# Transfers of a delta-rule attention regrouped and reordered

### What does this kernel compute?

```python
# attention: B, H, S, D = 4, 8, 768, 48; k_n = k / (norm(k) + 1e-6)
for t in range(S):
    y[:, :, t] = einsum('bhd,bhde->bhe', q[:, :, t], state)
    v_old = einsum('bhde,bhd->bhe', state, k_n[:, :, t])
    state += beta[:, :, t] * einsum('bhd,bhe->bhde', k_n[:, :, t], v[:, :, t] - v_old)
x = y.transpose(0, 2, 1, 3).reshape(B * S, H * D)          # 3072 x 384

# mixture: 8 experts, 384 -> 1024 -> 384
noisy = x @ w_gate + log1p(exp(x @ w_noise)) * noise
top2, weight = the two largest of noisy, softmax over the two
x = sum over the two of weight * (relu(x @ w1[e]) @ w2[e])

# dense: 384 -> 2048 -> 384
h = x @ w_in
out = (h * clip(h + 3, 0, 6) / 6) @ w_out
```

### What was edited?

- The halves of the 128 partitions hold batches 0, 1 and 2, 3 instead of 0, 2 and 1, 3. So the keys of a chunk come in two transfers instead of four, and so do the values; beta comes in 8 instead of 16. The queries still take four.
- Both inverses lie in one DRAM image and come back in two transfers of 512 KB instead of four of 256 KB.
- In SyncE's queue the store of the Gram image comes ahead of the load of the values, and the load of the keys stands between the store of the inverses and their loads.
- The gate's weights are loaded early in the prologue (at `c` = -3) instead of at `c` = 0.
- The zeros for the unused rows (3456 KB) go out in up to two pieces of 192 KB per chunk instead of one transfer at `c` = 3.
- On TensorE the logits of the chunk before come ahead of the product of scores and values.

```diff
@@ -141,16 +141,17 @@
 
         banks = [ctx.enter_context(nc.psum_tensor(f"bank{b}", [P, 512], F32)) for b in range(8)]
         XB, YB, TB, GB = (0, 2, 4, 6)
-        kin = [sb(f"kin{i}", [P, BP, H, D]) for i in range(2)]
-        vin = [sb(f"vin{i}", [P, BP, H, D]) for i in range(2)]
+        kin = [sb(f"kin{i}", [P, U, D]) for i in range(2)]
+        vin = [sb(f"vin{i}", [P, U, D]) for i in range(2)]
         qin = [sb(f"qin{i}", [P, H, BP, C]) for i in range(2)]
         kn = [sb(f"kn{i}", [P, H, BP, C]) for i in range(4)]
         kT = [sb(f"kT{i}", [P, H, P]) for i in range(3)]
         qT = [sb(f"qT{i}", [P, H, P]) for i in range(2)]
         KK = [sb(f"KK{i}", [P, U, C]) for i in range(3)]
         PT = [sb(f"PT{i}", [P, U, C]) for i in range(2)]
-        TT = [sb(f"TT{i}", [P, U, C]) for i in range(2)]
-        TN = [sb(f"TN{i}", [P, U, C]) for i in range(2)]
+        inv = [sb(f"inv{i}", [P, 2, U, C]) for i in range(2)]
+        TT = [t[:, 0, :, :] for t in inv]
+        TN = [t[:, 1, :, :] for t in inv]
         G16 = sb("G16", [P, U, C // 2])
         G32 = sb("G32", [P, U, C // 2])
         Vp = sb("Vp", [P, U, D])
...
@@ -175,6 +176,7 @@
         fprod = sb("fprod", [P, BK * BK])
         zero = sb("zero", [P, DM])
         TAIL = (2 * N, ys.shape[0])
+        TAILS = -(-(TAIL[1] - TAIL[0]) // (P * NCH))
         gx = sb("gx", [P, BP, DM])
         rt_bank = sb("rt_bank", [P, 2 * TA * E])
         rt = dict(rt)
...
@@ -267,35 +269,48 @@
         @block.sync
         def _(sp):
             def load(src, dst, c, done):
-                for bp in range(BP):
-                    for half in range(2):
-                        sp.dma_start(dst(bp, rows(half)),
-                                     src[2 * bp + half, :, c * C:(c + 1) * C, :].rearrange("h s d -> s h d")).then_inc(done, 16)
+                for half in range(2):
+                    sp.dma_start(dst[rows(half), :, 0:D],
+                                 src[BP * half:BP * half + BP, :, c * C:(c + 1) * C, :].rearrange("b h s d -> s (b h) d")
+                                 ).then_inc(done, 16)
 
             def load_k(c):
-                load(k, lambda bp, part: kin[c % 2][part, bp, :, :], c, k_in[c % 2])
+                load(k, kin[c % 2], c, k_in[c % 2])
 
             def load_v(c):
-                load(v, lambda bp, part: vin[c % 2][part, bp, :, :], c, v_in[c % 2])
+                load(v, vin[c % 2], c, v_in[c % 2])
 
             def load_q(c):
-                load(q, lambda bp, part: qin[c % 2][part, :, bp, 0:D], c, q_in[c % 2])
-
-            def diagonal(img, blk):
-                return bass.AP(img.tensor, blk * (BK * 2 * U * C + BK), [[C, 2 * U], [2 * U * C, BK], [1, BK]])
+                for half in range(2):
+                    for bp in range(BP):
+                        sp.dma_start(qin[c % 2][rows(half), :, bp, 0:D],
+                                     q[BP * half + bp, :, c * C:(c + 1) * C, :].rearrange("h s d -> s h d")).then_inc(q_in[c % 2], 16)
+
+            def diagonal(img, m, blk):
+                pitch = img.shape[1]
+                return bass.AP(img.tensor, 2 * U * C * m + blk * (BK * pitch + BK), [[C, 2 * U], [pitch, BK], [1, BK]])
 
             def solver_rows(blk):
                 return slice(2 * U * blk, 2 * U * blk + 2 * U)
 
-            def store_image(img, src, done):
+            def gram_out(x):
                 for half in range(2):
-                    sp.dma_start(img[:, U * C * half:U * C * (half + 1)], src[rows(half), :, :].rearrange("p u t -> p (u t)")
-                                 ).then_inc(done, 16)
-
-            def load_image(dst, img, done):
+                    sp.dma_start(img_k[:, U * C * half:U * C * (half + 1)],
+                                 KK[x % 3][rows(half), :, :].rearrange("p u t -> p (u t)")).then_inc(kk_out, 16)
+
+            def gram_blocks_in(x):
+                for blk in range(NBK):
+                    sp.dma_start(Ain[x % 2][solver_rows(blk), :, :], diagonal(img_k, 0, blk)).then_inc(diag_in[x % 2], 16)
+
+            def inverse_out(x):
+                for blk in range(NBK):
+                    sp.dma_start(diagonal(img_i, 0, blk), fs[x % 2][solver_rows(blk), :, :]).then_inc(t_out, 16)
+                    sp.dma_start(diagonal(img_i, 1, blk), fsn[x % 2][solver_rows(blk), :, :]).then_inc(t_out, 16)
+
+            def inverse_in(x):
                 for half in range(2):
-                    sp.dma_start(dst[rows(half), :, :].rearrange("p u t -> p (u t)"), img[:, U * C * half:U * C * (half + 1)]
-                                 ).then_inc(done, 16)
+                    sp.dma_start(inv[x % 2][rows(half), :, :, :].rearrange("p m u t -> p m (u t)"),
+                                 img_i.rearrange("t (m a n) -> a t m n", m=2, a=2)[half]).then_inc(t_in[x % 2], 16)
 
             load_k(0)
             load_k(1)
...
@@ -304,57 +319,59 @@
             load_v(0)
 
             for c in range(FIRST, NCH):
+                x, y = c + 3, c + 2
+                if there(x):
+                    sp.wait_ge(kk_ready, BP * (x + 1))
+                    wait(sp, diag_in[(x - 1) % 2], 16 * NBK * ((x + 1) // 2))
+                    gram_out(x)
                 if c >= 0 and there(c + 2):
                     sp.wait_ge(vp_ready, BP * (c + 1))
                     load_v(c + 2)
-                if there(c + 3):
-                    x = c + 3
-                    sp.wait_ge(kk_ready, BP * (x + 1))
-                    wait(sp, diag_in[(x - 1) % 2], 16 * NBK * ((x + 1) // 2))
-                    store_image(img_k, KK[x % 3], kk_out)
+                if there(x):
                     sp.wait_ge(kk_out, 32 * (x + 1))
                     wait(sp, solved, x - 1)
-                    for blk in range(NBK):
-                        sp.dma_start(Ain[x % 2][solver_rows(blk), :, :], diagonal(img_k, blk)).then_inc(diag_in[x % 2], 16)
-                    if x == 0:
-                        sp.wait_ge(zero_made, 1)
-                        store_image(img_t, PT[0], image_zeroed)
-                        store_image(img_n, PT[0], image_zeroed)
-                        load_q(1)
-                        load_v(1)
-                if there(c + 2):
-                    x = c + 2
-                    sp.wait_ge(solved, x + 1)
-                    if x == 0:
+                    gram_blocks_in(x)
+                if x == 0:
+                    sp.wait_ge(zero_made, 1)
+                    for half in range(2):
+                        for m in range(2):
+                            at = 2 * U * C * m + U * C * half
+                            sp.dma_start(img_i[:, at:at + U * C], PT[0][rows(half), :, :].rearrange("p u t -> p (u t)")
+                                         ).then_inc(image_zeroed, 16)
+                    load_q(1)
+                    load_v(1)
+                    for j in range(JD):
+                        sp.dma_start(rt["wgn"][:, j, 0:E], w_gate[j * P:(j + 1) * P, :]).then_inc(gate_in, 16)
+                        sp.dma_start(rt["wgn"][:, j, E:2 * E], w_noise[j * P:(j + 1) * P, :]).then_inc(gate_in, 16)
+                if there(y):
+                    sp.wait_ge(solved, y + 1)
+                    if y == 0:
                         sp.wait_ge(image_zeroed, 64)
-                    wait(sp, t_in[(x - 1) % 2], 64 * ((x + 1) // 2))
-                    for blk in range(NBK):
-                        sp.dma_start(diagonal(img_t, blk), fs[x % 2][solver_rows(blk), :, :]).then_inc(t_out, 16)
-                        sp.dma_start(diagonal(img_n, blk), fsn[x % 2][solver_rows(blk), :, :]).then_inc(t_out, 16)
-                    if c >= 0:
-                        sp.wait_ge(x0_mm, BP * (c + 1))
-                    sp.wait_ge(t_out, 16 * 2 * NBK * (x + 1))
-                    load_image(TT[x % 2], img_t, t_in[x % 2])
-                    load_image(TN[x % 2], img_n, t_in[x % 2])
+                    wait(sp, t_in[(y - 1) % 2], 32 * ((y + 1) // 2))
+                    inverse_out(y)
                 if there(c + 6) and c + 6 >= 2:
                     sp.wait_ge(kn_ready, c + 5)
                     load_k(c + 6)
+                if there(y):
+                    if c >= 0:
+                        sp.wait_ge(x0_mm, BP * (c + 1))
+                    sp.wait_ge(t_out, 16 * 2 * NBK * (y + 1))
+                    inverse_in(y)
                 if there(c + 4) and c + 4 >= 2:
                     sp.wait_ge(qT_mm, HG * (c + 3))
                     load_q(c + 4)
-                if c == 3:
-                    sp.wait_ge(zero_made, 2)
-                    sp.dma_start(ys[TAIL[0]:TAIL[1], :].rearrange("(r p) d -> p r d", p=P),
-                                 zero[:, :].unsqueeze(1).to_broadcast([P, (TAIL[1] - TAIL[0]) // P, DM])).then_inc(tail_cleared, 16)
                 if c == 0:
-                    for j in range(JD):
-                        sp.dma_start(rt["wgn"][:, j, 0:E], w_gate[j * P:(j + 1) * P, :]).then_inc(gate_in, 16)
```

(48 more changed lines are left out.)

### What does the profiler show before the change?

The page is one execution under the profiler, slowest core; times in us unless marked ns, Lnnn a source line. Parts: engine busy times, 40 slices in busy tenths (PEclk is TensorE's granted clock), DMA queues, the critical chain, the costliest instruction groups (busy, mean ns, idle before and its releaser), DMA issues. The chain is left out here.

```text
span 1445.0 us, 33985 instructions
## 1 busy us (share of the span) xinstructions
PE 1304.3 (90%) x14560; PEld 1239.8 (86%) x14561; DVE 462.8 (32%) x1033; ACT 372.7 (26%) x750; POOL 447.8 (31%) x574
## 2 busy tenths in 40 slices
PE   4887989999950999999999999996799999999998
PEld 3787988889950899999989999996698989898987
DVE  3231322323325222222222222222534344443432
ACT  3221222321212222222222222223223233333332
POOL 6543223332625634333333724241410101010000
PEclk9787887977775899999999999998799999999999
DMA  6666675564426333131313133131201111110000
GB/s 130 112 122 107 121 188 101 114 104 79 168 92 226 115 131 131 44 131 44 131 44 131 47 127 131 44 131 46 85 27 39 34 33 33 33 33 22 7 16 22
DMA packets 201204, 125.49 MB, mean 87 GB/s; under 512 B 161344, under 2 KB 185136, under 8 KB 200720
## 3 DMA queue, kind: packets, MB, share of 16 engines
q1 hardware_dynamic: 187968, 76.70, 22.7%
q0 software_dynamic: 13136, 47.30, 9.6%
HBM read 81.22 MB, written 42.73 MB: 86 GB/s over the span
## 5 line engine op out<-in xcount | busy, mean ns | idle before, releaser
L1215 DVE SCALAR_TENSOR_TENSOR hlo<-mbank,hhi 128x256 fp32r<-128x256 f32 x232 | 98.6, 425 | 354.6 <-ACT hhi L1168 354.6
L1168 ACT ACTIVATE hhi<-mbank 128x256 fp32r<-128x256 f32 x232 | 88.9, 383 | 369.0 <-PE mbank L1254 369.0
L1104 POOL TENSOR_TENSOR whi<-raw,unit 128x6144 fp32r<-128x6144 f32 x8 | 83.4, 10423 | 279.7 <-PE mbank L1267 266.9
L1267 PE MATMUL mbank<-whi,hhi 128*128 128x384 f32 x464 | 162.1, 349 | 0.0
L1267 PE MATMUL mbank<-wlo,hhi 128*128 128x384 f32 x464 | 158.0, 341 | 0.0
L1267 PE MATMUL mbank<-whi,hlo 128*128 128x384 f32 x464 | 157.6, 340 | 0.0
L1449 DVE SCALAR_TENSOR_TENSOR xall<-xall,mbank 128x512 f32<-128x512 f32 x96 | 66.1, 689 | 237.5 <-ACT xall L1385 237.5
L1347 POOL DMA_INDIRECT xall<-expert_out,slots x48 | 48.1, 1003 | 288.6 <-DVE xall L1408 227.6
L1385 ACT ACTIVATE xall<-mbank,three 128x512 f32<-128x512 f32 x96 | 66.0, 688 | 269.3 <-PE mbank L1484 269.3
L1498 PE MATMUL mbank<-whi,ghi 128*128 128x384 f32 x384 | 131.4, 342 | 0.1
L1498 PE MATMUL mbank<-wlo,ghi 128*128 128x384 f32 x384 | 129.9, 338 | 0.0
(11 more groups left out here) (221 smaller groups left out, 2192.0 us busy)
## 6 DMA issues: line engine op xcount, KB each, us to landing
raw<-in_moe_w POOLq DMA_DIRECT2D x14, 1536.0 KB, 9.8
xin<-expert_in SPq DMA_DIRECT2D x30, 384.0 KB, 3.2
expert_out<-yb SPq DMA_DIRECT2D x29, 384.0 KB, 2.5
gram_image<-KK SPq DMA_DIRECT2D x24, 256.0 KB, 3.4
TT<-inverse_image SPq DMA_DIRECT2D x24, 256.0 KB, 4.1
TN<-inverse_image_n SPq DMA_DIRECT2D x24, 256.0 KB, 5.2
kin<-in_k SPq DMA_DIRECT2D x48, 96.0 KB, 4.1
qin<-in_q SPq DMA_DIRECT2D x48, 96.0 KB, 3.6
```

Of the source, the lines that this page charges most:

```text
L1104: nc.gpsimd.tensor_tensor(whi[par][:, :], raw[:, :], unit[:, 0:1].to_broadcast([P, WC]), ALU.mult).then_inc(hi_split, 1)
L1168: nc.scalar.activation(hhi[:, f, :], bank[b][:, 0:TE], ACT.Relu).then_inc(hhi_done[b], 1)
L1215: nc.vector.scalar_tensor_tensor(out=hlo[:, f, :], in0=bank[b][:, 0:TE], scalar=0.0, in1=hhi[:, f, :].bitcast(F32), op0=ALU.max, op1=ALU.s ...
L1267: last = nc.tensor.matmul(bank[6 + r][:, 0:DM], h[:, f, r * P:(r + 1) * P], w[par][:, WH + f * DM:WH + (f + 1) * DM], start=(f == 0 and n ...
```

### What were the times without the change?

| what | value |
|---|---|
| median of three runs | 1440.91 us (1434.23 to 1442.82) |
| profiled execution: time, span | 1446.7 us, 1445.0 us |
| TensorE (PE) busy | 1304.3 us, 90% |
| VectorE (DVE), ScalarE (ACT), GpSimd (POOL) busy | 462.8, 372.7, 447.8 us |
| DMA packets and bytes | 201204, 125.49 MB; 161344 of them under 512 B |
| of these within the first 400 us | 166780, 49.08 MB; 158110 of them under 512 B |

### What did the forecast say?

The prediction took TensorE's nearly unbroken work in the attention as the bound, with transfers mostly ahead. Savings of 8.6 + 6 + 4, about 19 us, gave 1441 - 19 = 1422 us, between 1403 and 1438.

### Faster or slower?

The kernel now needs 1.2% more time.

The changed kernel took 1453.0 us (median of four runs, 1442.9 to 1462.4) against 1437.6 us of the kernel before: ratio 1.0125, 95% interval [1.0067, 1.0183]. Twelve later runs of it on another occasion gave 1447.8 us against 1440.5 us, ratio 1.0063 [1.0032, 1.0095]. So it is slower, by about 1%; a gain was forecast. The ratios compare runs of one occasion and leave out those more than 1.5% above the fastest run of their kernel, so they are not the quotients of the medians beside them.

What follows compares the result with a forecast made beforehand.

Steps and rivals of the forecast that it cites:

- the credit of 4 us: In SyncE's queue: fewer key and value loads, earlier Gram image store and shorter prologue together save 4 us, an estimate.
- The wait for the gate's weights, 8.6 us: At the first logits TensorE waits 8.6 us for weights loaded in loop step 0; loading them in the prologue recovers it.
- The zeros, 6 us: At the one large transfer of zeros, the long chunk takes 8.5 us more; sending pieces was credited with 6 of these.
- The way to a slower kernel that the prediction named: Zero pieces disturb nine chunks; three becoming 33.8 us cost 25 us, giving about 1457 us; slower by over 1%: 0.07.
- The logits ahead of the scores, 0: On TensorE in the attention, putting logits ahead of the scores moves work and removes none: 0 us.

### Why was the prediction wrong?

**The main cause.** The inverses of a chunk come back in two loads of 512 KB instead of four of 256 KB. That alone turned a gain into a loss: the changed kernel with these loads in four again, and everything else kept, took 1421.0 us, where the changed kernel took 1447.8 us and the kernel before 1440.5 us. By these medians the two loads cost 26.8 us; by the ratios to the kernel before, 0.9908 against 1.0063, 1.5% or some 22 us (0.0155 x 1440.5).

**How it costs.** In nearly every chunk TensorE stopped in the middle of a row of products, with its operands there, because its next block of instructions came late. Such a block is a transfer of 16 KB beside the data: each of the 79 stops of 0.9 us and more in ten profiles ended 1.2 to 1.8 us after the end of one. Most of the long stops fell in stretches in which keys, inverses, queries and zeros filled the DMA engines. The stops, which the profile puts down to issue, sum to 29.4 us with two loads of inverses and to 14.7 us with four. Each of the nine stops of 2 us and more in the first profile of the changed kernel was followed, 1.8 to 4.5 us after it began, by a fall of the granted clock from 1.00 to 0.50. From 60 us to the end of the attention TensorE was granted 0.84 and was busy for 326.5 us with two loads, 0.90 and 305.0 us with four. So 14.7 us of stops, 21.5 us of slower work and 3.0 us of a longer wait for the first inverses (3.6 against 0.6 us) make up, with 39.2, the 38.9 us by which loop step 11, the last, began later in the one profile (408.1 against 369.2 us). These two profiled executions lie further apart (1452.7 and 1414.2 us) than the medians do, so the shares hold for them and not for the medians.

Stops by issue are not all that sets the clock. The kernel before had only 15.0 us of them and yet was granted 0.82 and was busy for 325.1 us in its profile. So in the profiles most of the 31.5 us by which the kernel with four loads reached loop step 11 earlier than the kernel before (369.2 against 400.7 us) is faster work, 20 us of it, which no term of the prediction names.

**The step that failed** is the credit of 4 us for fewer loads, an earlier Gram image and a shorter prologue, as a saving in a queue that is mostly ahead of TensorE. It is right that the queue is ahead, and that its time is not on the path. But the transfers it issues share the DMA engines with something that is on the path, TensorE's own instructions, and of these the prediction took no account. The short idle times by issue were in the trace of the kernel before, 15.0 us of them, the largest 2.6 us. In place of a gain the inverses' loads measured a loss of 22 to 27 us. The loads of keys and values in two instead of four had no measurable effect beside inverses in four loads (0.9895 with both in four, 0.9908 with the inverses alone). Beside inverses in two loads, keys and values in four took 1456.6 us (1.0153 against 1.0063), rather worse, for which no run gives the reason.

**The wait for the gate's weights, 8.6 us.** The mechanism was right: the wait went. What it gave back in time is less sure. Loop step 2 began at 132.8 us before, at 125.2 us with the weights early and the inverses in four loads, and at 130.5 and 123.6 us in two profiles of the changed kernel. The changed kernel with the weights loaded late again waited for them 1.7 us and took 1446.3 us (1.0055), within the interval of the changed one (1.0063 [1.0032, 1.0095]).

**The zeros, 6 us.** The kernel before with the zeros in pieces alone lost its long chunk (29.2 us in place of 33.8) and took 1434.5 us, a ratio of 1.0020 [0.9972, 1.0069]: no gain can be measured, so the term was too large. It rested on a comparison of the chunk of 33.8 us, with the zeros in it, and the one before it of 25.3 us. The kernel before shows a chunk just as long without zeros right behind (us, us of PE, ..., granted clock, DMA share, GB/s):

```profile
163.98:189.23 25.25, 23.93 (x743) 22.69 (x738) 8.93 (x20) 7.34 (x15) 7.34 (x24) 1.00 0.61 109
189.23:223.01 33.78, 28.98 (x745) 27.69 (x739) 8.66 (x20) 7.44 (x15) 8.88 (x28) 0.80 0.80 198
223.01:256.78 33.77, 31.23 (x743) 29.99 (x738) 9.04 (x21) 7.44 (x15) 15.31 (x51) 0.75 0.63 124
```

The chunk of 25.3 us was one of the few at a granted clock of 1.00, and the merge of 3.63 us, taken as a mark of the zeros, stands in the chunk behind them too. So the 8.5 us were not the zeros' alone.

**The way to a slower kernel that the prediction named** was pieces of zeros that disturb nine chunks instead of one. The picture of a disturbed chunk was right, 39.2 us and 64 products at 3.6 us, but the cause was not: with the pieces alone the stops were 13.1 us, and the changed kernel with the zeros in one transfer kept 30.4 us. Whether they add a little to the large loads (1442.2 us without the pieces, 1447.8 with them) stays open within the intervals.

**The logits ahead of the scores, 0**, and the order of the queue: nothing against it. With the old order the kernel took 1444.6 us and kept 30.3 us of stops. With the inverses in four loads the kernel took 1421.0 us, near the 1422 us that was forecast, but that is no proof of the sum: its 6 us for the zeros could not be measured, and 20 us of faster work, in the profiles, are in none of its terms. That the two numbers meet is in part luck.

**What stays open** is why two loads of 512 KB do more harm than four of 256 KB. The same bytes filled the DMA engines for the same 10 us in both. What differs is when the block of instructions begins: in the stops of 1.5 us and more it began between 1.1 us before and 1.8 us after TensorE had run out with two loads, always 0.6 to 1.7 us before with four, and it took 1.1 to 1.7 us in both. The queries, issued right behind the inverses, landed in 6.9 us with two loads and in 5.1 us with four. Two loads are issued 1.6 us faster (1.32 against 2.91 us in loop step 1), and each puts twice the bytes on an engine at once. On the second the Trainium skill, page "DMA: Bandwidth & Descriptors", section "Queues, rings and completion order", says that an engine goes round between its queues and changes only after a whole packet of one, several descriptors long. By that rule a block of instructions could wait longer behind a larger transfer. In the stop of 4.34 us that is not what stood before it: there the packets were nearly all under 512 B, the size of the queries' rows (192 B) and not of the inverses' (4 KB). No run here separates the two readings. An attempt with two loads cut by kind (one of the plain inverses, one of the transposed) instead of by half of the partitions took 1559.1 us because each then ran on about two of the 16 engines, and answered neither.

### What carries over to other kernels?

Fewer and larger transfers are not free even where no engine waits for them: before merging them, look in the trace for idle times put down to issue while the DMA share is near 1, see whether each ends behind a transfer of instructions, and count what a clock drop behind it costs. Undo parts one at a time when a change bundles several; here one of six parts lost some 22 us and hid a gain of 13 us by the ratio (0.9908 of 1440.5), 19.5 us by the medians. Before a long stretch is put down to what stands in it, look whether its neighbours without that are as long, and at which granted clock. And after any change of a transfer's form compare its time to landing and the DMA share while it runs.

### What did the runs show of the hardware?

- TensorE can stand still for 2 to 5 us with operands ready, most often while data transfers fill the DMA engines (share 1.05 to 1.23 in the stretches around the stop of 4.34 us), because its next instructions come late: all 79 stops of 0.9 us and more ended 1.2 to 1.8 us after a transfer of 16384 bytes of instructions did. In two executions of the same program it stopped at the same instructions.
- After such a stop of 4.34 us the granted clock went from 1.00 to 0.50, 3.4 us after the stop began, and stayed there for 24 us, nearly to the end of the chunk.
- A load of 512 KB that brings one kind of inverse to all 128 partitions, from two blocks of 64 rows, ran at a DMA share of 0.13 and 53 GB/s; the same bytes cut by half landed in 7.2 us (median). The Trainium skill, page "DMA: Bandwidth & Descriptors", section "Rules for kernel authors", says that the slowest dimension of the access patterns sets how many engines a transfer uses, so that an outermost dimension smaller than 16 confines it. The trace agrees: the outermost dimension on the DRAM side is the pair of halves, and 0.13 is about two of 16.
- The issue of one of these transfers took SyncE's queue 0.6 to 0.7 us at the quickest, and no more for 512 KB than for 96 KB: in the changed kernel two loads of inverses of 512 KB took 1.16 us, two of keys of 192 KB 1.31 us, four of queries of 96 KB 2.64 us. At other places it took longer, four queries up to 3.47 us.
